# Recurrence, attention experts and feed-forward on one core: the recurrence of each later batch moved into the feed-forward of the batch ahead

**Profiler page.** The page is one execution under the profiler, slowest core; times in us unless marked ns, Lnnn a source line. Parts: engine busy times, 40 slices in busy tenths (PEclk is TensorE's granted clock), DMA queues, the critical chain, the costliest instruction groups (busy, mean ns, idle before and its releaser), DMA issues.

```text
span 795.4 us, 17722 instructions
## 1 busy us (share of the span) xinstructions
PE 733.4 (92%) x6922; PEld 678.7 (85%) x6922; DVE 441.6 (56%) x1056; ACT 368.0 (46%) x838; POOL 149.1 (19%) x159
## 2 busy tenths in 40 slices
PE   4887888887799999999899999989999999999998
PEld 4766766676788799999779999987899998879998
DVE  5888888886567643136675212667622246764221
ACT  4667767775356532125664112457512235662210
POOL 4567566764101100000011000001100000110000
PEclk9999999999899999999999999999999999999999
DMA  6665857675100010000001000000100000000000
GB/s 168 173 149 115 228 120 184 149 144 112 53 1 1 17 45 21 21 11 11 1 2 60 21 16 7 21 1 1 62 11 11 21 21 1 2 2 1 21 21 21
DMA packets 102193, 40.63 MB, mean 51 GB/s; under 512 B 86000, under 2 KB 101488, under 8 KB 102128
## 3 DMA queue, kind: packets, MB, share of 16 engines
q1 hardware_dynamic: 101856, 38.55, 19.0%
q0 software_dynamic: 272, 1.18, 0.5%
HBM read 30.19 MB, written 9.54 MB: 50 GB/s over the span
## 4 chain that ended last, share of the span: by engine, by line
PE 69%; DVE 11%; ACT 9%; issue 7%; POOL 1%; ACTq 0%; DVEq 0%; DMA 0%; SPq 0%; POOLq 0%
PE sc_ps L1459 20%; PE tp L1581 19%; PE sc_ps L1596 5%; PE tp L1488 4%; PE mx_ps L1502 3%; PE tp L1459 3%; PE mx_ps L1459 3%; DVE grow L1009 3%; DVE suf L991 2%; PE sc_ps L1471 2%; PE mx_ps L1596 2%; ACT pr L878 1%; DVE carry L1046 1%; ACT scrap L772 1%; PE sc_ps L1473 1%
## 5 line engine op out<-in xcount | busy, mean ns | idle before, releaser
L966 ACT ACTIVATE hT_hi<-sc_ps 128x256 fp32r<-128x256 f32 x144 | 54.8, 384 | 192.5 <-PE sc_ps L1459 192.5
L1459 PE MATMUL sc_ps<-aT_hi,w_hi 128*128 128x256 f32 x432 | 123.1, 285 | 0.0
L1459 PE MATMUL sc_ps<-aT_hi,w_lo 128*128 128x256 f32 x432 | 122.2, 283 | 0.0
L1459 PE MATMUL sc_ps<-aT_lo,w_hi 128*128 128x256 f32 x432 | 122.2, 283 | 0.0
L1301 DVE SCALAR_TENSOR_TENSOR hT_lo<-sc_ps,hT_hi 128x256 fp32r<-128x256 f32 x144 | 60.7, 424 | 72.0 <-ACT hT_hi L966 71.4
L1581 PE MATMUL tp<-w_hi,hT_hi 128*128 128x384 f32 x288 | 97.2, 338 | 0.0
L1581 PE MATMUL tp<-w_hi,hT_lo 128*128 128x384 f32 x288 | 96.8, 336 | 0.0
L1581 PE MATMUL tp<-w_lo,hT_hi 128*128 128x384 f32 x288 | 96.7, 336 | 0.0
L757 POOL TENSOR_TENSOR spread<-coef,gate 128x256 f32<-128x256 f32 x24 | 14.2, 612 | 367.0 <-issue 325.6
L1459 PEld LDWEIGHTS sc_ps<-aT_lo,w_hi 128*128 128x128 f32 x432 | 82.3, 190 | 0.0
L1459 PEld LDWEIGHTS sc_ps<-aT_hi,w_lo 128*128 128x128 f32 x432 | 82.3, 190 | 0.0
(11 more groups left out here) (185 smaller groups left out, 1707.9 us busy)
## 6 DMA issues: line engine op xcount, KB each, us to landing
nat_w<-in_w SPq DMA_DIRECT2D x16, 288.0 KB, 3.3
nat_k<-in_k SPq DMA_DIRECT2D x16, 288.0 KB, 3.8
nat_r<-in_r SPq DMA_DIRECT2D x16, 288.0 KB, 4.1
vc<-in_v SPq DMA_DIRECT2D x32, 144.0 KB, 2.9
stage<-in_moe_w_ch SPq DMA_DIRECT2D x6, 768.0 KB, 5.7
x_scratch<-ystage SPq DMA_DIRECT2D x16, 288.0 KB, 4.2
out<-ost SPq DMA_DIRECT2D x24, 192.0 KB, 1.9
xs<-x_scratch SPq DMA_DIRECT2D x3, 1152.0 KB, 5.6
```

The source lines that it names most:

```text
L966: nc.scalar.activation(hT_hi[:, n % FT, :], sc_ps[:, n % 4 // 2, n % 2, 0:TF], ACT.Relu).then_inc(h_hi, 1)
L1459: last = pe.matmul(o, a, c, start=(i == 0), stop=(i == len(ops) - 1), skip_group_check=True)
```

**Starting point.**

| what | value |
|---|---|
| median of 3 runs | 799.12 us (798.75 to 799.48) |
| profiled execution, its span | 796.91 us, 795.4 us |
| PE busy, share of the span | 733.4 us, 92% |
| DVE busy | 441.6 us, 56% |
| ACT busy | 368.0 us, 46% |
| POOL busy | 149.1 us, 19% |
| the span in slices of 19.9 us: PE, tenths | 4887888887799999999899999989999999999998 |
| the same: DVE, tenths | 5888888886567643136675212667622246764221 |
| one scan `suf`, 128x127 | 411 ns, x96 |

**Computes.**

```python
def _attn_ref(r, k, v, w, u):            # r, k, v, w: (4, 8, 768, 48), u: (8, 48)
    state = np.zeros((B, H, D, D))
    for t in range(S):
        cur = np.einsum('bhd,bhe->bhde', u[None] * kt, vt)
        y[:, :, t] = np.einsum('bhd,bhde->bhe', rt, state + cur)
        state = wt[:, :, :, None] * state + np.einsum('bhd,bhe->bhde', kt, vt)
    return y

def _moe_ref(x, w_gate, wq, wk, wv, wo):  # x: (4, 768, 384), wq, wk, wv: (4, 384, 64)
    topk = np.argpartition(-logits, 2, axis=-1)[..., :2]   # logits = x @ w_gate
    for e in range(4):
        a = softmax(scale * (x @ wq[e]) @ (x @ wk[e]).T, causal)
        out += gate_e * (a @ (x @ wv[e]) @ wo[e])

def _moe2_ref(x, g_ln, w_ch1, w_ch2):     # w_ch1: (384, 1536)
    return x + np.maximum(layer_norm(x) * g_ln @ w_ch1, 0) @ w_ch2
```

**Modification.** All of `w` (4.7 MB) is loaded once and tested directly: ACT takes exp(256 (0.76 - w)) and exp(256 (w - 1.3)) with sums, and these replace the sums of squares. Rows of w, k, r are loaded into the padded tiles by DMA, one head at a time in runs of 192 bytes; the ACT copies from unpadded tiles are gone, as is the way of the diagonal sums over HBM. Tiles of a unit are single now, not double. Only the four units of batch 0 run ahead of the walks, in plain order. The units of batch b+1 are cut into pieces placed at steps ("ticks") of the feed-forward of batch b: 72 ticks (three pairs of row tiles, each 12 steps of the first product and 12 of the second), the first unit from tick 12, a unit every 13 ticks. These units use two PSUM banks, `mx_ps`. The feed-forward weights are loaded whole, and split during the attention rounds of batch 0.

```diff
+        def wide_bank(un, piece):
+            if un >= HP:
+                return mx_ps[:, :, :].rearrange("p a n -> p (a n)")[:, 0:S]
+            bank = {"w": sc_ps[:, 0, :, :], "k": sc_ps[:, 1, :, :], "r": tp2[:, :, :], "back": mx_ps[:, :, :]}[piece]
+            return bank.rearrange("p a n -> p (a n)")[:, 0:S]
+        def pair_bank(un, g):
+            if un >= HP:
+                return mx_ps[:, :, :]
+            return sc_ps[:, 1, :, :] if g == 0 else tp2[:, :, :]
+        def kv_bank(un):
+            return mx_ps[:, 0, :]
+        def y_bank(un, g):
+            if g == 0:
+                return mx_ps[:, 1, :]
+            return mx_ps[:, 0, :] if un >= HP else sc_ps[:, 1, 0, :]
+        FIRST, PERIOD = 12, 13
+        OF_M = 2 * FT
...
+            def load_heads(x, un, dst, done):
+                b, hp = divmod(un, HP)
                 for hh in range(2):
...
+                    sp.dma_start(dst[:, :, hh, 0:D], x[b, 2 * hp + hh].rearrange("(c p) d -> p c d", p=P)
+                                 ).then_inc(done, 16)
+            def load_first(b):
+                un = b * HP
+                load_heads(w, un, pad_w, w_in)
+                load_heads(k, un, pad_k, k_in)
+                load_heads(r, un, pad_r, r_in)
+                sp.dma_start(ubc[:, :, :].rearrange("p q n -> p (q n)"),
+                             u.rearrange("h d -> (h d)").partition_broadcast(P)).then_inc(u_in, 16)
+                load_heads(v, un, vc, v_in)
+            def load_rows(un):
+                sp.wait_ge(w_full, un)
+                load_heads(w, un, pad_w, w_in)
+                sp.wait_ge(k_full, un)
+                sp.wait_ge(rk_ok, un)
+                load_heads(k, un, pad_k, k_in)
+                sp.wait_ge(asum_ok, un)
+                load_heads(r, un, pad_r, r_in)
...
+            all_w = w.rearrange("b h s d -> (b h s d)").rearrange("(p x) -> p x", p=P)
+            for j, home in enumerate((check_a, check_b)):
+                sp.dma_start(home[:, :], all_w[:, j * (WL // 2):(j + 1) * (WL // 2)]).then_inc(check_in[j], 16)
+            load_expert(0)
+            load_expert(2)
+            for un in range(HP):
+                if un + 1 < HP:
+                    load_rows(un + 1)
+                store_y(un)
+                if un + 1 < HP:
+                    load_heads(v, un + 1, vc, v_in)
+                if un == 1:
                     load_expert(1)
...
+                if un == 2:
+                    sp.dma_start(w2_raw[:, :, :], w_ch2.rearrange("(t p) n -> p t n", p=P)
+                                 ).then_inc(w2_in, 16)
+                    sp.dma_start(w1_raw[:, :, :], w_ch1.rearrange("(t p) n -> p t n", p=P)
+                                 ).then_inc(w1_in, 16)
+            sp.wait_ge(rows_read, 1)
+            general = sp.value_load(rows_ok[0:1, 1:2], min_val=0, max_val=B * S)
...
+            def check(j):
+                act.wait_ge(check_in[j // 2], 16)
+                wide = WL // CHECKS
+                rows = (check_a, check_b)[j // 2][:, j % 2 * wide:(j % 2 + 1) * wide]
+                for side, scale in ((0, STEEP), (1, -STEEP)):
+                    act.wait_ge(check_ok, 2 * j + side)
+                    nc.scalar.activation(scrap[:, :], rows, ACT.Exp, bias=edges[:, side:side + 1], scale=scale,
+                                         accum_out=sums_w[:, 2 * j + side:2 * j + side + 1]).then_inc(check_ok, 1)
+            def decays_out(un):
+                act.wait_ge(w_full, un + 1)
+                act.wait_ge(grow_ok, un)
+                nc.scalar.activation(wT[:, :], wide_bank(un, "w"), ACT.Copy).then_inc(wt_ok, 1)
...
+            act.wait_ge(const_ok, 1)
+            decays_out(0)
+            for un in range(HP):
+                back_out(un)
+                early(un, 0)
+                early(un, 1)
+                states(un)
+                if un + 1 < HP:
+                    decays_out(un + 1)
+                if un < HP - 1:
+                    check(un)
+                    high_expert(un)
+                if un == HP - 2:
+                    check(HP - 1)
+            def unit(b, t):
+                for i in range(HP):
+                    un, at_tick = (b + 1) * HP + i, t - FIRST - PERIOD * i
+                    if at_tick == -1 and i == 0:
+                        decays_out(un)
+                    if at_tick == 4:
+                        back_out(un)
+                    if at_tick == 6:
+                        early(un, 0)
+                    if at_tick == 8:
+                        early(un, 1)
+                    if at_tick == 9:
+                        states(un)
+                    if at_tick == 10 and i + 1 < HP:
+                        decays_out(un + 1)
...
+            def carried(un):
+                dve.wait_ge(kv_full, un + 1)
+                dve.wait_ge(y_full, un * G)
+                for c in range(NC - 1):
+                    if c:
+                        dve.wait_ge(carry_ok, un * (NC - 1) + c)
+                    for hh in range(2):
+                        rows, cols = slice(hh * HALF, (hh + 1) * HALF), slice(hh * D, (hh + 1) * D)
+                        kv = kv_bank(un)[rows, c * PW + hh * D:c * PW + hh * D + D]
+                        if c == 0:
+                            last = dve.tensor_copy(carry[rows, 0, cols], kv)
+                        else:
+                            last = dve.scalar_tensor_tensor(out=carry[rows, c, cols], in0=carry[rows, c - 1, cols],
+                                                            scalar=whole[rows, un % 2, c:c + 1], in1=kv,
+                                                            op0=ALU.mult, op1=ALU.add)
+                    last.then_inc(carry_ok, 1)
...
+            def unit(b, t):
+                for i in range(HP):
+                    un, at_tick = (b + 1) * HP + i, t - FIRST - PERIOD * i
+                    if at_tick == -3 and i == 0:
+                        fresh(b + 1)
+                    if at_tick == -1 and i == 0:
+                        decays(un, FRONT)
+                        decays(un, REAR)
+                    if at_tick == 0:
+                        keys(un)
+                    if at_tick == 1:
+                        growth(un, FRONT)
+                    if at_tick == 2:
+                        growth(un, REAR)
+                    if at_tick == 3:
+                        queries(un)
+                    if at_tick == 5:
+                        masked(un, 0)
+                    if at_tick == 7:
+                        masked(un, 1)
+                        sums(un)
+                    if at_tick == 9:
+                        carried(un)
+                    if at_tick == 11 and i + 1 < HP:
+                        decays(un + 1, FRONT)
+                    if at_tick == 12:
+                        if i + 1 < HP:
+                            decays(un + 1, REAR)
+                        y_half(un, 0)
+                        y_half(un, 1)
...
+                pe.wait_ge(k_in, un * 32 + 32)
+                pe.wait_ge(y_out, un * G)
+                if un >= HP:
+                    pe.wait_ge(wt_ok, un + 1)
+                bank = wide_bank(un, "k")
+                for c in range(NC):
+                    last = pe.transpose(bank[:, c * P:(c + 1) * P], channels(pad_k, c), ident[:, :])
...
+            for un in range(HP):
+                key_rows(un)
+                query_rows(un)
+                keys_back(un)
+                pairs(un, 0)
+                pairs(un, 1)
+                key_values(un)
+                if un + 1 < HP:
+                    decay_rows(un + 1)
+                outputs(un, 0)
+                outputs(un, 1)
+            pe.wait_ge(flags_ok, 2)
+            pe.wait_ge(wt_ok, HP)
+            pe.matmul(sc_ps[0:1, 0, 0, 0:1], row_ok[:, :], ones[:, 0:1], start=True, stop=True).then_inc(rows_full, 1)
+            def unit(b, t):
+                for i in range(HP):
+                    un, at_tick = (b + 1) * HP + i, t - FIRST - PERIOD * i
+                    if at_tick == -1 and i == 0:
+                        decay_rows(un)
+                    if at_tick == 0:
+                        key_rows(un)
+                    if at_tick == 2:
+                        query_rows(un)
+                    if at_tick == 4:
+                        keys_back(un)
+                    if at_tick == 5:
+                        pairs(un, 0)
+                    if at_tick == 7:
+                        pairs(un, 1)
+                    if at_tick == 8:
+                        key_values(un)
+                    if at_tick == 10 and i + 1 < HP:
+                        decay_rows(un + 1)
+                    if at_tick == 11:
+                        outputs(un, 0)
+                    if at_tick == 12:
+                        outputs(un, 1)
...
                         if m == 0:
                             after_pair(b, NPAIR - 1, f, IN_FFN)
...
+                        if more:
```

(151 more changed lines are left out.)

701 lines of the change are left out of this document (249 added, 452 removed).

**Effect.** Change in run time: +16.2%.

The changed kernel takes 927.4 us (median of 4 runs, 926.8 to 931.0), the kernel before 798.9 us in the same runs: 1.162 times as long, 95% interval 1.159 to 1.165. The profiled execution of the changed kernel has a span of 925.6 us.

A forecast was written before the change was run, and what follows sets the result against it. It took TensorE to bound the walks and a dependent chain the new front: 799 - 93 (front) + 109 (moved work) + 20 (waits) + 3 (weight splits) = 838, shaded to 832 us, range 798 to 862.

The forecast's parts named there:

- The direction: Whole kernel: the change makes it slower, chance 0.80; same 0.03, faster 0.17.
- The front: Units ahead of the walks: four instead of sixteen, first batch starting at about 115 us, giving back some 93 us.
- 20 to 22 us a unit: Front: units run one after the other along a dependent chain of scans, products, masks, carries, pairs and outputs.
- The work moved to TensorE: Feed-forward: twelve units meet a full TensorE at 9.1 us each, adding 109 us.
- The six us that the prediction took off again: Final sum: 838 us shaded to 832 because the starts used for unit costs include gaps.
- 1 to 3 us of PE waits a unit, about 20 in all: Feed-forward: TensorE waits added because the units' period is hardly longer than their dependent chain.
- a period of 23 us and a chain of 22: Feed-forward: thirteen steps plus 9 us of PE work last about 23 us, a unit's dependent chain some 22.
- the moved weight splits: First batch's attention rounds: splitting the feed-forward weights there may cost 3 us more.
- The passes that vanished: Padding copies and Square passes: off the final limit, so their removal was given no gain.

**Why the prediction was wrong.**

The main cause of the measured 927.4 us is that the twelve recurrence units in the feed-forward of the three walks ahead of the last lengthen these by 215 us: 109.8 is their own TensorE work, about 69 is TensorE waiting for their inputs, and about 36 is work done more slowly at the low clock that came with the waits. Taking the units out of the front gave back only 102.7, and the first walk grew by 17 us on its own. The direction was forecast; the size was not: 832 us, range 798 to 862.

**The front, right in size, in part by luck.** The prediction gave back 93 us, with a first walk at 115 us and 20 to 22 us a unit. It began at 104.9, which gave 102.7. With all sixteen units in front in the changed form, each further one cost 20.7 us. But the prediction built its 20 to 22 us from scans of 0.41 to 0.46 us, and the growth scans took 0.72 us in the mean and the clock was at 0.65: the estimate had room for both without naming them.

**The work moved to TensorE, right.** Start-to-start times gave 9.1 us a unit, 109 in all. With only the TensorE pieces of the later units kept, waiting for nothing, the kernel took 819.7 us against 710.4 without them: 109.4. The six us that the prediction took off again, because its starts might include gaps, were not there to take.

**The waits, wrong.** The step that failed is the term "1 to 3 us of PE waits a unit, about 20 in all". What stood in its place was 105.4 us, 8.8 a unit: 69.4 us more idle time of TensorE (5.8 a unit) and 36.0 us for slower products, read by comparing the three walks with those of the kernel that keeps the TensorE pieces alone. The prediction had both numbers, a period of 23 us and a chain of 22, and concluded that they almost fit. But a piece stands at a fixed step in TensorE's own order, so a late input stops the feed-forward behind it, and an early one gives nothing back: TensorE waited 24.0 us at the back transposes for the scaled queries, 11.4 at the decay transposes for the carry, 5.6 at the key-values for the masked copies. A sum over the period hides this. Two more waits are paid once a batch and stood in no term: 14.0 us for a batch's first rows and 12.6 for x on its way over HBM.

Parts of the 105 us were removed by experiment. Letting POOL's products wait until the scans and the scaled queries were done took 39.6 us off the kernel (887.8 us), 34.0 of it in the three walks. The growth scans had averaged 706 ns where the prediction used 0.46 us from the kernel before, because the new copy of the decays puts both inputs in SBUF and POOL works beside them; that it takes both was shown by letting the front's scans read PSUM again, which brought them to 460 ns with POOL unchanged. Clearing the padded tiles at the first step, so that the loads of a batch's first unit come in time, took 17 us more (870.9 us). In the three walks 54 us then still stood over the pieces alone, 40.4 of it idle time and 13.6 slower products: waits on the carry (11.4 us), on x (12.4), on the queries (8.5) and on the masked copies (5.6). This rest was read from the trace; no experiment removed it. Starting a batch's first unit two steps sooner cut the wait for x to 5.5 us, but other waits took its place (872.6 us).

**The clock, not in the prediction.** It had counted TensorE at full clock. Over the three walks the mean granted clock was 0.93 in the changed kernel and 0.99 with the pieces alone, and the same products took 36.0 us longer, a third of the excess. It followed the waits: with the one wait for POOL and the earlier clearing it was 0.97, and 13.6 us of the 36.0 were left. From there 63 us of products without use in the remaining gaps did not pay: they made the kernel 22 us slower. Whether they would pay in the changed kernel itself is open.

**The first walk, mis-sized.** The prediction gave the moved weight splits 3 us; with no later unit at all the first walk took 158.5 us instead of 141.3. In that walk 9.7 of the 17.2 us are slower products at a mean clock of 0.94 instead of 1.00 (0.84 from 98 to 130 us), and 7.5 are idle time, most of it waits on ACT in the attention rounds that now hold the splits. That the splits cause these waits was not tested.

**The passes that vanished, not contradicted.** The prediction gave nothing for them. Judging the range from w in the kernel before did not help: 808.7 and 809.4 us in two places of ACT's order, against 799 to 800. These runs put other passes in place of the old ones; no run takes passes away, and none bears on the padding copies.

**What to carry to other kernels.**

Moving work into the shadow of a stage pays only if the engine that bounds that stage has room. Here even the bare TensorE pieces, waiting for nothing, made 819.7 us of 799: the twelve units cost 109.8 us inside, and the shorter front gave back only 102.7, since it had run at 13 us a unit and the four that stayed took over 20 each; the first walk lost another 17. Lay a dependent chain against the bounding engine's own order step by step, with slack at each step, not as one sum per period. And when a copy from PSUM to SBUF gives a VectorE instruction two SBUF inputs, look at what GpSimd does at that moment.

**What the runs showed of the hardware.**

The growth scans of 128x127 with both inputs in SBUF took 458 ns in the median of 96, 706 in the mean and up to 1616 ns, with POOL products of 1.4 us beside them. With the same inputs and the POOL products moved behind them, all 96 took between 454 and 483 ns; with one input in PSUM and POOL unchanged, all 24 scans of the front took between 452 and 482 ns. The excess of the longest, 1158 ns, is most of one POOL product. The Trainium skill, page "SBUF — State Buffer", section "SBUF: two separate sides", says that a VectorE instruction with two SBUF inputs and a GpSimd one that reads SBUF take turns on a shared port pair, each holding it for its whole length. The trace agrees, and the run with PSUM inputs is its counterpart.

TensorE's granted clock went down to its half level (1.2 GHz) in the changed kernel's front, where waits of 2 to 5 us came again and again: it was 0.65 on average from 0 to 105 us, and 0.50 over the first walk's transposes behind it, which took 421 ns instead of 272. Up to 200 us in the kernel before it was between 0.91 and 1.00, with TensorE busy for 32 to 34 us of 40 from 40 us on.
